# Value loads merged, routing loads and half of w_in loaded later, one subtraction moved, in a fused attention and mixture-of-experts kernel

### What does this kernel compute?

```python
def _attn_ref(q, k, v, n_sink, window):      # q, k, v: (2, 8, 768, 64); n_sink 4, window 128
    scores = scale * np.matmul(q, k.transpose(0, 1, 3, 2))
    keep = is_sink | in_window               # first 4 keys, and the last 128 keys up to the query
    scores = np.where(keep, scores, -1000000000.0)
    a = np.exp(scores - np.max(scores, axis=-1, keepdims=True))
    a = a / (np.sum(a, axis=-1, keepdims=True) + 1e-09)
    return np.matmul(a, v)

def _moe_ref(x, w_in, w_out):                # x: (1536, 512), w_in: (512, 2048), w_out: (2048, 512)
    h = x @ w_in
    return (h - np.tanh(h)) @ w_out

def _moe2_ref(x, w_gate, w_noise, noise, w1, w2):   # 8 experts, w1: (8, 512, 1024), w2: (8, 1024, 512)
    noisy_logits = x @ w_gate + np.log1p(np.exp(x @ w_noise)) * noise
    # the two best experts of each token, softmax of their two logits as weights
    out[tokens of e] += weight * (np.maximum(x[tokens of e] @ w1[e], 0.0) @ w2[e])
    ...
```

### Which lines change?

The values are laid out anew in DRAM: behind the six tiles of a pair come the ten half tiles with the sink rows already below them, so `load_v` makes two transfers, each with one long run to a partition, where it made four. The five routing loads move from behind the first values to behind the last `w_out` load; `load_v(1)` moves behind the queries and keys of pair 2. The second half of `w_in` is loaded in four parts behind the attention's loads, where it was one load in pair 7. On VectorE the subtraction of the second half of a pair's output moves from the start of the next pair but two to the end of the pair before. The laying out is done on the host, outside the measured time.

```diff
--- before.py
+++ after.py
@@ -397,7 +397,7 @@
         pool_step = sem("pool_step")
         qk_loaded = [sem(f"qk_loaded{b}") for b in range(2)]
         v_loaded = [sem(f"v_loaded{b}") for b in range(2)]
-        w_in_loaded = [sem(f"w_in_loaded{part}") for part in range(CH + 1)]
+        w_in_loaded = [sem(f"w_in_loaded{part}") for part in range(2 * CH)]
         w_out_loaded = [sem(f"w_out_loaded{g}") for g in range(len(W_OUT_GROUPS))]
         rounded = sem("rounded")
         w_in_rounded = sem("w_in_rounded")
@@ -530,11 +530,8 @@
                 sp.dma_start(kT[p % 2][:, :, :], k[p, :, :, :]).then_inc(qk_loaded[p % 2], 16)
 
             def load_v(p):
-                sp.dma_start(v_rows[p % 2][:, :, :], v[p, :, :, :]).then_inc(v_loaded[p % 2], 16)
-                sp.dma_start(v_half[p % 2][0:D, 0::2, :], v[p, D:P, 0:QT - 1, :]).then_inc(v_loaded[p % 2], 16)
-                sp.dma_start(v_half[p % 2][0:D, 1::2, :], v[p, 0:D, 1:QT, :]).then_inc(v_loaded[p % 2], 16)
-                sp.dma_start(v_half[p % 2][D:HKEYS, :, :], v[p, 0:n_sink, 0:1, :].to_broadcast([n_sink, HALVES - 2, 2 * D])
-                             ).then_inc(v_loaded[p % 2], 16)
+                sp.dma_start(v_rows[p % 2][:, :, :], v[p, :, 0:QT, :]).then_inc(v_loaded[p % 2], 16)
+                sp.dma_start(v_half[p % 2][0:HKEYS, :, :], v[p, 0:HKEYS, QT:, :]).then_inc(v_loaded[p % 2], 16)
 
             sp.dma_start(qT[0][:, 0:WIN], q[0, :, 0:WIN]).then_inc(first_qk, 16)
             sp.dma_start(kT[0][:, 4:8, :], k[0, :, 4:8, :]).then_inc(second_qk, 16)
@@ -544,10 +541,8 @@
             w_out_view = w_out.rearrange("(f p) n -> p f n", p=P)
 
             def load_w_in(part):
-                if part < CH:
-                    sp.dma_start(w_in_raw[:, 0, part, :], w_in_view[:, 0, part, :]).then_inc(w_in_loaded[part], 16)
-                else:
-                    sp.dma_start(w_in_raw[:, 1, :, :], w_in_view[:, 1, :, :]).then_inc(w_in_loaded[part], 16)
+                half, c = part // CH, part % CH
+                sp.dma_start(w_in_raw[:, half, c, :], w_in_view[:, half, c, :]).then_inc(w_in_loaded[part], 16)
 
             def load_w_out(g):
                 lo, hi = W_OUT_GROUPS[g]
@@ -555,36 +550,38 @@
 
 
             load_v(0)
-            load_v(1)
+            for p in range(2, PAIRS):
+
+                sp.wait_ge(scores_ready, 2 * QT * (p - 1))
+                load_qk(p)
+                if p == 2:
+                    load_v(1)
+                if p > 2:
+
+                    sp.wait_ge(attn_ready, 2 * (p - 2))
+                    load_v(p - 1)
+                if p in W_IN_PAIRS:
+                    load_w_in(W_IN_PAIRS.index(p))
+            sp.wait_ge(attn_ready, 2 * (PAIRS - 2))
+            load_v(PAIRS - 1)
+
+            sp.wait_ge(scores_ready, 2 * QT * PAIRS)
+            load_w_out(0)
+            sp.wait_ge(turned, 6 * (PAIRS - 1))
+            load_w_out(1)
+            load_w_in(CH)
+            sp.wait_ge(turned, 6 * PAIRS)
+            load_w_out(2)
+            for part in range(CH + 1, 2 * CH):
+                load_w_in(part)
+            sp.wait_ge(attn_dve, 2 * PAIRS)
+            load_w_out(3)
             sp.dma_start(w_route[:, :, 0:E], w_gate.rearrange("(c p) e -> p c e", p=P)).then_inc(route_loaded, 16)
             sp.dma_start(w_route[:, :, E:2 * E], w_noise.rearrange("(c p) e -> p c e", p=P)).then_inc(route_loaded, 16)
             for blk in range(NBLK):
                 sp.dma_start(noise_sb[:, blk * KB:(blk + 1) * KB, :],
                              noise[token(blk * KB):token(blk * KB) + BLK, :].rearrange("(i p) e -> p i e", p=P)
                              ).then_inc(route_loaded, 16)
-            for p in range(2, PAIRS):
-
-                sp.wait_ge(scores_ready, 2 * QT * (p - 1))
-                load_qk(p)
-                if p == PAIRS - 1:
-                    load_w_in(CH)
-                if p > 2:
-
-                    sp.wait_ge(attn_ready, 2 * (p - 2))
-                    load_v(p - 1)
-                if p in W_IN_PAIRS:
-                    load_w_in(W_IN_PAIRS.index(p))
-            sp.wait_ge(attn_ready, 2 * (PAIRS - 2))
-            load_v(PAIRS - 1)
-
-            sp.wait_ge(scores_ready, 2 * QT * PAIRS)
-            load_w_out(0)
-            sp.wait_ge(turned, 6 * (PAIRS - 1))
-            load_w_out(1)
-            sp.wait_ge(turned, 6 * PAIRS)
-            load_w_out(2)
-            sp.wait_ge(attn_dve, 2 * PAIRS)
-            load_w_out(3)
 
             sp.wait_ge(consts_ready, 3)
             sp.dma_start(sorted_x.rearrange("(e r) n -> r e n", e=E)[0:P, :, :],
@@ -877,7 +874,7 @@
 
             def round_w_in(j):
                 piece = slice(j * WIDE, (j + 1) * WIDE)
-                act.wait_ge(w_in_loaded[min(j // 2, CH)], 16)
+                act.wait_ge(w_in_loaded[j // 2], 16)
                 act.copy(w_in_hi[:, piece], w_in_flat[:, piece]).then_inc(w_in_rounded, 1)
 
             def probs_out(p, g):
@@ -1167,8 +1164,6 @@
                 mask(p, 1, 1)
                 if p >= 1:
                     inverse(p - 1, 1)
-                if p >= 3:
-                    attn_out(p - 3, 1)
                 if p >= 2:
                     probs_out(p - 1, 0)
                 mask(p, 2, 0)
@@ -1192,8 +1187,9 @@
                     probs_out(0, 1)
                 if p >= 1:
                     probs_out(p - 1, 2)
-
-            attn_out(PAIRS - 3, 1)
+                if p >= 2:
+                    attn_out(p - 2, 1)
+
             inverse(PAIRS - 1, 1)
             probs_out(PAIRS - 1, 0)
             attn_out(PAIRS - 2, 0)
@@ -1620,7 +1616,7 @@
                 last.then_inc(attn_ready, 1)
 
             def first_half(p):
-                pe.wait_ge(v_loaded[p % 2], 64 * (p // 2 + 1))
+                pe.wait_ge(v_loaded[p % 2], 32 * (p // 2 + 1))
                 pe.wait_ge(probs_act, 3 * p + 2)
                 pe.wait_ge(probs_dve, 3 * p + 2)
                 if p >= 1:
@@ -1894,11 +1890,18 @@
     sinks = np.arange(n_sink)
     halves = np.arange(S).reshape(2 * tiles, P // 2)
     with_sinks = np.stack([np.concatenate([h, sinks]) for h in halves])
+    by_tile = v.reshape(B * H // 2, 2, tiles, P, D).transpose(0, 3, 2, 1, 4).reshape(B * H // 2, P, tiles, 2 * D)
+    by_half = by_tile.reshape(B * H // 2, 2, P // 2, tiles, 2 * D).transpose(0, 2, 3, 1, 4).reshape(B * H // 2, P // 2, 2 * tiles, 2 * D)
+    of_sinks = np.repeat(by_tile[:, 0:n_sink, 0:1, :], 2 * tiles - 2, axis=2)
+    with_values = np.zeros((B * H // 2, P, 3 * tiles - 2, 2 * D), v.dtype)
+    with_values[:, :, 0:tiles, :] = by_tile
+    with_values[:, 0:P // 2, tiles:, :] = by_half[:, :, 1:2 * tiles - 1, :]
+    with_values[:, P // 2:P // 2 + n_sink, tiles:, :] = of_sinks
     turned = [a.transpose(0, 1, 3, 2).reshape(B * H // 2, 2 * D, S) for a in (q, k)]
     laid = {
         "q": turned[0],
         "k": turned[1][:, :, with_sinks],
-        "v": v.reshape(B * H // 2, 2, tiles, P, D).transpose(0, 3, 2, 1, 4).reshape(B * H // 2, P, tiles, 2 * D),
+        "v": with_values,
     }
 
     nc = bacc.Bacc("TRN2", target_bir_lowering=False, num_devices=1)
```

More of the change, by code:

```diff
@@ L583, in _ @@
             load_w_out(1)
+            load_w_in(CH)
             sp.wait_ge(turned, 6 * PAIRS)
             load_w_out(2)
+            for part in range(CH + 1, 2 * CH):
+                load_w_in(part)
             sp.wait_ge(attn_dve, 2 * PAIRS)
             load_w_out(3)
+            sp.dma_start(w_route[:, :, 0:E], w_gate.rearrange("(c p) e -> p c e", p=P)).then_inc(route_loaded, 16)
+            sp.dma_start(w_route[:, :, E:2 * E], w_noise.rearrange("(c p) e -> p c e", p=P)).then_inc(route_loaded, 16)
+            for blk in range(NBLK):
+                sp.dma_start(noise_sb[:, blk * KB:(blk + 1) * KB, :],
+                             noise[token(blk * KB):token(blk * KB) + BLK, :].rearrange("(i p) e -> p i e", p=P)
+                             ).then_inc(route_loaded, 16)
             sp.wait_ge(consts_ready, 3)
```

### What does the profiler show before the change?

One profiled execution on the slowest core, in us unless ns is written; L12 is line 12 of the kernel. 1 busy time (PEld: TensorE's weight loads), 2 busy tenths in 40 slices (PEclk: granted clock), 3 DMA queues, 4 the chain that ended last, 5 costly groups with the idle time before them and its releaser, 6 DMA issues.

```text
span 698.9 us, 13792 instructions
## 1 busy us (share of the span) xinstructions
PE 682.9 (98%) x4244; PEld 566.4 (81%) x4245; DVE 357.7 (51%) x831; ACT 213.2 (31%) x503; POOL 423.6 (61%) x230
## 2 busy tenths in 40 slices
PE   7899999999999999999999999999999999999997
PEld 6787888888888888888887888888888888888885
DVE  5577432222454224542466665657556656565654
ACT  7699542222332223322251211221112111121111
POOL 6466769600002100029869889979993999976382
PEclk9999999999999999999999999999999999999999
DMA  8678486000112101145283698597877787867677
GB/s 200 199 242 280 144 291 261 0 1 1 22 26 75 60 1 21 25 135 209 73 334 107 207 311 280 175 324 210 272 261 249 266 284 256 264 191 227 200 241 256
DMA packets 95079, 125.50 MB, mean 180 GB/s; under 512 B 27008, under 2 KB 61120, under 8 KB 94528
## 3 DMA queue, kind: packets, MB, share of 16 engines
q1 hardware_dynamic: 52944, 67.43, 31.0%
q10 hardware_dynamic: 38256, 44.98, 19.0%
q0 software_dynamic: 3840, 12.59, 5.6%
HBM read 83.54 MB, written 39.32 MB: 176 GB/s over the span
## 4 chain that ended last, share of the span: by engine, by line
PE 88%; DMA 3%; POOL 2%; SPq 2%; DVE 2%; issue 2%; ACT 1%; POOLq 0%; ACTq 0%
PE bank L1784 21%; PE bank L1829 21%; PE bank L1650 19%; PE bank L1697 19%; PE bank L1603 2%; DMA gathered_b<-sorted_y,arena 2%; PE bank L1594 1%; POOL gathered_b L822 1%; PE bank L1569 1%; PE bank L1796 1%; PE bank L1596 1%; SPq L562 1%; DMA arena<-in_k 1%; POOL gathered_b L834 0%; ACT arena L874 0%
## 5 line engine op out<-in xcount | busy, mean ns | idle before, releaser
L743 POOL TENSOR_TENSOR ring<-ring_raw,ring 128x2048 fp32r<-128x2048 f32 x32 | 147.7, 4615 | 2.5
L1829 PE MATMUL bank<-ring,hidT_hi 128*128 (+1 forms) x448 | 138.3, 390 | 0.0
L741 POOL TENSOR_TENSOR ring<-ring_raw,ones 128x2048 fp32r<-128x2048 f32 x32 | 115.3, 3605 | 23.6 <-DMA ring_raw<-in_moe_w 23.6
L791 POOL DMA_INDIRECT sorted_x<-y_rows,arena x24 | 23.5, 979 | 173.6 <-issue 92.8
L1784 PE MATMUL bank<-ring,xsT_hi 128*128 x464 | 124.5, 390 | 0.2 <-DVE xsT_lo L1340 0.2
L1697 PE MATMUL bank<-gated_hi,w_out_sb 128*128 128x512 f32 x384 | 118.4, 390 | 0.0
L1784 PEld LDWEIGHTS bank<-ring,xsT_hi 128*128 128x128 f32 x464 | 86.9, 188 | 18.8 <-issue 1.1
L1829 PEld LDWEIGHTS bank<-ring,hidT_hi 128*128 128x128 f32 x448 | 83.9, 188 | 17.2
L1829 PE MATMUL bank<-ring,hidT_lo 128*128 (+1 forms) x224 | 87.3, 390 | 0.0
L1206 DVE TENSOR_TENSOR bank<-bank,arena 128x512 f32<-128x512 f32 x48 | 33.5, 697 | 103.3 <-ACT arena L938 103.0
L1697 PEld LDWEIGHTS bank<-gated_hi,w_out_sb 128*128 128x128 f32 x384 | 71.9, 188 | 14.8
(11 more groups left out here) (227 smaller groups left out, 982.4 us busy)
## 6 DMA issues: line engine op xcount, KB each, us to landing
ring_raw<-in_moe_w SPq DMA_DIRECT2D x48, 512.0 KB, 5.4
hid_by_lane<-hid ACTq DMA_DIRECT2D x28, 512.0 KB, 3.6
hid_lanes<-hid_by_lane ACTq DMA_DIRECT2D x28, 512.0 KB, 4.8
ring_raw<-in_moe_w SPq DMA_DIRECT2D x8, 1024.0 KB, 6.3
sorted_y<-ys ACTq DMA_DIRECT2D x30, 256.0 KB, 3.6
xs<-sorted_x ACTq DMA_DIRECT2D x100, 64.0 KB, 3.5
sorted_y<-zeros SPq DMA_DIRECT2D x1, 4864.0 KB, 25.0
arena<-in_v SPq DMA_DIRECT2D x8, 384.0 KB
```

The lines of the kernel that those rows point to most:

```text
L741: pool.tensor_tensor(hi, raw, one_like(raw), ALU.mult).then_inc(rounded, 1)
L743: ins = pool.tensor_tensor(lo, raw, hi.bitcast(F32), ALU.subtract)
L791: pool.indirect_dma_start(out=sorted_x[:, :], out_offset=bass.IndirectOffsetOnAxis(ap=row_at[k][:, kk:kk + 1], axis=0), in_=y_rows_all[:, ...
L1829: last = pe.matmul(bank[into][:, :], x[:, c * P:(c + 1) * P], ring[:, bass.ds(at * 2 * WE + (w + CH * FE + c * DM), DM)], start=c == 0 and ...
```

### How fast was the old version?

| | |
|---|---|
| time, median of 3 runs | 700.36 us (700.17 to 702.77) |
| profiled execution | 700.72 us, span 698.9 us |
| TensorE matmul busy | 682.9 us (98% of the span) |
| VectorE, ScalarE, GpSimd busy | 357.7, 213.2, 423.6 us |
| TensorE busy in 0 to 10, 10 to 20, 20 to 30 us | 7.67, 6.42, 9.04 us |
| ScalarE busy in 30 to 40, 40 to 50, 50 to 60, 60 to 70 us | 9.50, 9.15, 9.75, 9.75 us |
| granted clock in 20 to 30 us, and in the stretches of 10 us beside it | 0.83, 1.00 |
| granted clock in 21 to 24 us | 0.62 |
| DMA share in 60 to 70 us | 0.94 |
| loads of a pair's keys (7), issue to landing, median | 6.5 us |
| load of w_in's second half (2,048 KB), issue to landing | 13.4 us |

### Faster or slower?

New time over old: 1.0051, so slower.

The changed kernel took 704.74 us (median of 11 runs, 702.93 to 706.57), the kernel before 700.36 us (11 runs, 697.62 to 703.54). The ratio on record, from all 22 runs, is 1.0051, with a 95% interval of 1.0029 to 1.0072 (that of the two medians is 1.0063): slower by half a per cent, where 695.0 us were forecast. The profiled execution took 703.81 us with a span of 702.1 us, against 700.72 and 698.9 us.

What follows compares the result with a forecast made beforehand. TensorE, busy 98% of the span, was taken as the bound, with gains only in the first 77 us: 3.24 + 1.1 + 0.8 + 0.3 = 5.4 us, so 700.4 - 5.4 = 695.0 us, between 693.0 and 697.3 us.

Steps and rivals of the forecast that it cites:

- The transfers of values are on no path: Loads of values, attention: claimed that nothing on the path waits for them, so they add no term to the sum.
- The wait of 3.24 us for pair 2's keys goes: TensorE at pair 2, until 20.96 us: with routing loads moved, keys issue near 8 us and land before 17.7 us; 3.24 us.
- 1.1 us more from the clock behind that wait: Pair 2, first scores to second half's values: 3.70 us against pair 3's 2.57 at granted clock 0.62; 1.1 us returns.
- 0.8 us from the stall of 1.70 us in pair 7: TensorE amid pair 7's values: taken for late instructions while w_in's second half fills the DMA engines; half counted, 0.8 us.
- 0.3 us from the moved subtraction: Attention: second_half freed of about 0.15 us wait a pair, but ScalarE, 92 to 98% busy, holds the pace; 0.3 us.
- Nothing later gives it back: After the attention: w_in's second half, issued from about 70 us, is first rounded at 92.8 us, so no gain is lost.
- the other way to a loss that was named: First block: w_in's parts land after their ScalarE roundings, delaying TensorE some 7 us or more; 703 us; slower given 0.05.

### Why was the prediction wrong?

**Main cause.** The new load of values by halves has 68 rows, and its packets occupy about four of the core's 16 DMA engines: its 68 packets of 5,120 bytes were in flight four or fewer at a time for 97% of their time, for 6.0 us a pair. The loads of keys and of parts of w_in that are issued behind it have 128 packets each. In all ten of them 96 packets landed within 3.5 us of the first, and the other 32, a quarter, only after a gap of 1.7 to 4.8 us. A load is done when its last packet is: the keys landed in 11.1 us instead of 6.5, w_in's parts in 11.8 instead of 5.8 us. ScalarE, which rounds pieces of w_in between exponentials, stood 1.56 and 3.75 us for them, and TensorE stood for ScalarE; behind the second wait a low clock cost 1.6 us more. With only the number of rows of this load altered, 80 instead of 68 (the 12 more are zeros), the kernel took 695.92 us, 0.9922 of the kernel before (0.9896 to 0.9949), against 1.0051 (1.0029 to 1.0072) with 68; with 72 rows it took 696.34 us; with the old four loads of values put back it took 695.3 us. With the new loads of values as the only change to the kernel before, it took 716.69 us, 1.020 of it (1.0166 to 1.0233). So the loads of values cost some 9 us of the changed kernel (1.0051 less 0.9922 is 1.3%), 7.18 us of them in the attention (79.02 against 71.84 us to the start of the dense layer), and the rest of the change gains between 5 and 7 us.

The Trainium skill, page DMA: Bandwidth & Descriptors, section on why a DMA increments its semaphore by 16 and not by 1, states the rule: the number of engines is the largest up to 16 that divides the slowest dimension of both sides of the transfer, here its rows. For 68 rows that is 4, for 72 it is 12 and for 80 it is 16, and 16 for the old loads of 64 rows. The packets of this case agree: at most 5 or 6, 13 to 15, and 16 to 18 were in flight in a load of 68, 72 and 80 rows. By the same page of the Trainium skill, section Queues, rings and completion order, each engine takes the descriptors of a ring in order; the late quarter of the keys and of the w_in parts agrees with that.

**Step by step.**

- *The transfers of values are on no path.* This is the step that failed. No instruction waited for the values in the changed kernel, so the sentence is true of that load by itself; but the sum put the new transfers at nothing on the strength of it, without asking how long they keep which engines from the loads behind them. Those loads, the keys and w_in's first parts, are on the path. The term was worth 9 us, more than all the gains.
- *The wait of 3.24 us for pair 2's keys goes.* Right. Pair 2 began at 17.59 us instead of 20.96 us, 3.37 us sooner.
- *1.1 us more from the clock behind that wait.* Right in mechanism and size, where the loads let it show: from pair 2 to pair 3 took 9.57 us before (granted clock 0.62 from 21 to 24 us) and 8.35 us with 80 rows, 1.2 us less. In the changed kernel it was eaten by ScalarE's wait of 1.56 us: the pair took 10.03 us.
- *0.8 us from the stall of 1.70 us in pair 7, put down to w_in's large load.* Wrong reason. A stall with no releaser appeared with that load gone: 1.62 us in the changed kernel, 1.08 us with the old loads, 1.80 us with 72 rows, 0.57 us with 80, each in an earlier pair. So the stall does not hang on that load. The gain of 5.69 us by the start of the dense layer with 80 rows holds 1.13 us of it, as 0.57 is less than 1.70 us; that this is near the 0.8 us forecast is luck, since with 72 rows the stall was as long as before.
- *0.3 us from the moved subtraction, since ScalarE holds the pace.* It gave nothing that shows: pair 3 took 8.34 us with it and 8.35 us without. The pace was read wrongly: with 80 rows the chain of waits from 17 to 45 us runs through TensorE's own matmuls for 99% of that time. ScalarE was busy for 95% of 30 to 40 us, but TensorE for 98% of it already before the change.
- *Nothing later gives it back: the late half of w_in.* Right. Its first rounding came at 94.28 us without a wait, and ScalarE waited for no later part, so the other way to a loss that was named, those parts landing too late, did not happen. It was w_in's first parts that came late, through another cause.

**The size.** The sum of 5.4 us and the time of 695.0 us are near the kernel with 80 rows or with the old loads, though not in all their terms: of the 5.69 us gained there by the start of the dense layer, 3.42 us are the wait for pair 2's keys, 1.22 us the clock behind it, 1.13 us the shorter stall without a releaser, and the subtraction nothing. The changed kernel's dense layer began 1.49 us later than before (79.02 against 77.53 us): 5.69 us of gain less the losses in pairs 2, 4 and 6. The clock had a part: behind ScalarE's wait of 3.75 us TensorE had 0.68 and 0.75 of its speed for 6 us, and three groups of matmuls took 3.94 us that take 2.34 us at full speed. Against the kernel with 80 rows pair 2 lost 1.68 us, pair 4 lost 5.09 us and pair 6 lost 0.85 us.

**What stays open.** The attention shows 1.49 us of the 3.2 us between the two profiled spans. TensorE's last matmul began 2.42 us later than before, of which 0.6 us is one wait in the expert layers for the halves of `hidT_lo`; the remaining 0.8 us lies behind it, in the last gathers. Whether those belong to the change or to differences between runs (the kernel before spread over 5.9 us) was not tried. Nor does the trace name the engines that carried the 68 rows; it shows only that a quarter of the packets behind them was held up. What the stall without a releaser is stays open too: with 72 rows it took 1.80 us, the granted clock behind it was 0.50, that pair took 11.58 us instead of 8.35, and that execution was 2 us slower than the other three. The queries, issued just ahead of the keys, show 5.3 us to landing and no delay; they count on the same semaphore as the keys, so that figure may not be their own, and this was not tested.

### What carries over to other kernels?

Choose the number of rows of a load so that it has a large divisor up to 16, or pad it: here 12 rows of zeros (60 KB more a pair) were worth 1.3% of the whole kernel, and 4 rows did nearly as much. Judge a merged transfer by how its packets spread, and not only by its bytes and issues, and look at the time to landing of the loads behind it. A load that no one waits for can still be on the path through the queue it shares.

### What did the runs show of the hardware that was not expected?

- A load of 340 KB in 68 rows had packets in flight for 6.0 us; 400 KB in 80 rows took 3.2 us and 360 KB in 72 rows 3.3 us.
- 72 and 80 rows gave the same time within their intervals (0.9916 and 0.9922), and their packets were in flight for nearly as long: 13 to 15 at once did as well as 16 to 18.
- A load of 128 packets behind the 68 rows landed in two parts, 96 packets early and 32 late. Its time to landing tells only of the last one.
- Two loads of 68 rows ahead of the three noise loads made SyncE spend 10.94 us on issuing these, 5.37 us before, so the keys behind them were issued late, too.
- TensorE's longest stall with no releaser in the profile took 0.57 to 1.80 us in the attention stage of each of the six kernels, at a place that moved from kernel to kernel.
